# Solve levels of a delta-rule attention: the transposed inverse by VectorE's 32x32 block transpositions, compact w, query rests on GpSimd

## The diff under test

In the inversion, z was updated at each level by its own matmuls (`level_z` on TensorE) and an addition on VectorE; the first t was made by 16 TensorE transpositions and a ScalarE copy. Now t alone is updated by matmuls, and z is written by one VectorE transposition of 32x32 blocks of the whole tile (`level_z` on VectorE, levels 0 to 3), and so is the first t, the other way round. The last level's off-diagonal 32x32 corner doesn't stay in its block, so VectorE transposes it into `corner`, and two matmuls with constant shift matrices bring it to the other rows (`move_z`); ScalarE copies it as before. The tile w holds only the 32 columns in use (64x32 instead of a block-diagonal 128x128 for each head): one VectorE instruction over 128 partitions masks it instead of two over 64, it needs no clearing, and the matmuls of `level_t` have 32 columns instead of 64. Apart from that, the low part of the queries moves from VectorE to GpSimd; to that end ScalarE first scales the queries in place (`query_up`), one more ScalarE instruction.

```diff
 # GpSimd
+        def query_rests(u):
+            pool.wait_ge(q_high, u + 1)
+            tt(kq[u % KQ][:, 1, :, 1, :], qf[u % 2][:], kq[u % KQ][:, 0, :, 1, :], ALU.subtract).then_inc(q_rest, 1)
...
             if live(g):
                 beta_rests(g)
+                query_rests(g)
             if live(f):
                 z_odd(f)
 # ScalarE
+        def query_up(u):
+            act.wait_ge(q_in[u % 2], 16 * (u // 2 + 1))
+            copy(qf[u % 2][:], qf[u % 2][:], UP).then_inc(q_up, 1)
         def query(u):
...
-            copy(kq[u % KQ][:, 0, :, 1, :], qf[u % 2][:], UP).then_inc(q_high, 1)
+            copy(kq[u % KQ][:, 0, :, 1, :], qf[u % 2][:]).then_inc(q_high, 1)
-        def first_t(u):
...
         def last_z(u):
-            act.wait_ge(z_prod[u % 2], levels_of(u, NL - 1))
-            copy(odd(z[u % ZS], NL - 1), odd_even(whole_(za[u % 2]), NL - 1)[:, :, :, 1, :]).then_inc(z_last, 1)
+            act.wait_ge(z_moved, u + 1)
+            copy(z[u % ZS][:, :, C // 2:C], moved(u)).then_inc(z_last, 1)
 # VectorE
-        def query(u):
...
+        def first_t(u):
+            dve.wait_ge(z_first, u + 1)
+            need(dve, zl_prod, u - TS + 1)
+            nc.vector.transpose(flat(t[u % TS]), flat(z[u % ZS])).then_inc(t_first, 1)
-        def level_w(u, l, r):
+        def level_w(u, l):
             dve.wait_ge(w_prod[u % 2], levels_of(u, l))
...
-            to = odd_even(w[l][r:r + C, :, r:r + C], l)[:, :, :, 0, :]
-            tt(to, odd_even(whole_(ta[u % 2]), l)[r:r + C, :, :, 0, :], keep[r:r + C], ALU.mult).then_inc(w_ready[u % 2], 1)
+            to = w[l][:].rearrange("p h (m s) -> p h m s", s=LEVELS[l])
+            tt(to, odd_even(whole_(ta[u % 2]), l)[:, :, :, 0, :], keep, ALU.mult).then_inc(w_ready[u % 2], 1)
         def level_z(u, l):
-            dve.wait_ge(z_prod[u % 2], levels_of(u, l))
-            to = odd(z[u % ZS], l)
-            tt(to, odd_even(whole_(za[u % 2]), l)[:, :, :, 1, :], to, ALU.add).then_inc(z_ready[u % 2], 1)
+            dve.wait_ge(t_ready[u % 2], levels_of(u, l))
+            nc.vector.transpose(flat(z[u % ZS]), flat(t[u % TS])).then_inc(z_ready[u % 2], 1)
+        def last_corner(u):
+            dve.wait_ge(t_ready[u % 2], levels_of(u, NL - 1))
+            need(dve, z_moved, u)
+            nc.vector.transpose(corner[:], t[u % TS][:, :, 0:C // 2]).then_inc(corner_made, 1)
...
             if live(y):
-                level_w(y, 2, 0)
-                level_w(y, 2, C)
+                level_z(y, 1)
+                level_w(y, 2)
             if live(n):
+                last_corner(n)
                 r_full(n)
...
+            if live(f):
+                first_t(f)
 # TensorE
-        def first_t(u):
...
-            for h in range(H):
-                for r in SIDES:
-                    last = nc.tensor.transpose(tile(out, r, h), z[u % ZS][r:r + C, h, :], ident[r:r + C, :])
...
         def level_t(u, l):
...
-                    last = mm(tile(ta[u % 2], r, h), z[u % ZS][r:r + C, h, :], w[l][r:r + C, h, r:r + C],
+                    last = mm(half_of(tile(ta[u % 2], r, h), l, 0), z[u % ZS][r:r + C, h, :], w[l][r:r + C, h, :],
                               start=False, stop=True, skip_group_check=True)
-        def level_z(u, l):
-            if l == NL - 1:
-                mm(half_of(za[u % 2], l, 1), identh[:], half_of(z[u % ZS][:].rearrange("p h c -> p (h c)"), l, 1),
-                   start=True, stop=False, skip_group_check=True)
-            for h in range(H):
-                last = mm(za[u % 2][:, h * C:h * C + C], w[l][:, h, :], z[u % ZS][:, h, :],
-                          start=l < NL - 1, stop=True, skip_group_check=True)
-            last.then_inc(z_prod[u % 2], 1)
+        def move_z(u):
...
+            mm(moved(u), lift[:], corner[:], start=True, stop=False, skip_group_check=True)
+            mm(moved(u), stay[:], z[u % ZS][:, :, C // 2:C], start=False, stop=True, skip_group_check=True).then_inc(z_moved, 1)
```

More of the change, by code:

```diff
@@ L162, in attention @@
     kq = copies("kq", KQ - 2, [P, 2, HP, 2, P], F16)
-    w = copies("w", 1, [P, H, P], F16)
+    nh = copies("n_high", 2, [P, H, C], F16)
     kf, qf = copies("k_in", 2, [P, H, D]), copies("qT_in", 2, [P, HP, P])
@@ L173, in attention @@
     nd = copies("n_diag", NS_, [P, H, P], F16)
-    w += copies("w_more", NL - 1, [P, H, P], F16)
-    nh = copies("n_high", NS_, [P, H, C], F16)
+    w = copies("w", NL, [P, H, C // 2], F16)
+    nh += copies("n_high_more", NS_ - 2, [P, H, C], F16)
+    corner = m.sb("corner", [P, H, C // 2], F16)
+    lift, stay = m.sb("lift", [P, P], F16), m.sb("stay", [P, P], F16)
     kbp = copies("kb_pair", KB, [P, 2, H, C], F16)
@@ L214, in attention @@
     flipped, kT = m.sem("flipped"), m.sem("kT")
-    q_high, q_rest = m.sem("q_high"), m.sem("q_rest")
+    q_up, q_high, q_rest = m.sem("q_up"), m.sem("q_high"), m.sem("q_rest")
     na_prod, na_masked = m.sem("na_prod"), m.sem("na_masked")
@@ L219, in attention @@
     t_prod, t_ready = m.sems("t_prod"), m.sems("t_ready")
-    z_prod, z_ready = m.sems("z_prod"), m.sems("z_ready")
+    z_moved, z_ready = m.sem("z_moved"), m.sems("z_ready")
     z_last = m.sem("z_last")
@@ L229, in attention @@
     norm_in, beta_in = m.sems("norm_keys_in", len(GROUPS)), m.sem("beta_in")
-    w_cleared = m.sem("w_cleared")
+    t_first, corner_made = m.sem("t_first"), m.sem("corner_made")
     squared, summed, rooted = m.sem("norm_squared"), m.sem("norm_summed"), m.sem("norm_rooted")
@@ L250, in odd, with flat @@
         return odd_even(ap[:], l)[r, h, :, 1, :]
+    def flat(a):
+        return a[:].rearrange("p h c -> p (h c)")
     def half_of(a, l, e):
@@ L267, in slot, with moved @@
         return side[r:r + C, bank, n * P:n * P + (2 * D if wide else D)]
+    def moved(u):
+        return za[u % 2][:, 0:H * C // 2].rearrange("p (h c) -> p h c", c=C // 2)
     def turned(bank):
@@ L274, in levels_of @@
         return (u // 2) * NL + l + 1
-    def turns_of(u, l):
-        return (u // 2) * (NL + 1) + l + 2
     def adds_of(u, l):
@@ L360, in more_constants @@
                 select(a[:], ALU.not_equal, one_, 0, [[-1, P]], 1)
+            for a, down in ((lift, C // 2), (stay, 0)):
+                fill(a[:], 0.0)
+                for r in SIDES:
+                    at = r + C // 2 - down
+                    select(a[:, at:at + C // 2], ALU.not_equal, 1.0, -(r + C // 2), [[-1, C // 2]], 1)
             pool.sem_inc(consts, 1)
@@ L473, in norm_roots @@
             nc.scalar.activation(root[:, norm_columns(i)], squares[:, norm_columns(i)], ACT.Sqrt, scale=0.25).then_inc(rooted, 1)
-        def clear_w(l):
-            a = w[l][:].rearrange("p h c -> p (h c)").bitcast(F32)
-            copy(a, zero.broadcast_to(list(a.shape))).then_inc(w_cleared, 1)
+        def query_up(u):
+            act.wait_ge(q_in[u % 2], 16 * (u // 2 + 1))
+            copy(qf[u % 2][:], qf[u % 2][:], UP).then_inc(q_up, 1)
         def query(u):
-            act.wait_ge(q_in[u % 2], 16 * (u // 2 + 1))
             need(act, y_prod, u - KQ + 1)
-            copy(kq[u % KQ][:, 0, :, 1, :], qf[u % 2][:], UP).then_inc(q_high, 1)
+            act.wait_ge(q_up, u + 1)
+            copy(kq[u % KQ][:, 0, :, 1, :], qf[u % 2][:]).then_inc(q_high, 1)
         def key_T(u, i):
@@ L502, in a_highs @@
             copy(ah[u % AS][:], na[u % 2][:, :, 1, :]).then_inc(a_high, 1)
-        def first_t(u):
-            act.wait_ge(t_prod[u % 2], turns_of(u, -1))
-            copy(t[u % TS][:], ta[u % 2][:, 0:H * C // 2].bitcast(F16).rearrange("p (h c) -> p h c", c=C))\
-                .then_inc(t_ready[u % 2], 1)
         def turn(u, l):
-            act.wait_ge(t_prod[u % 2], turns_of(u, l))
+            act.wait_ge(t_prod[u % 2], levels_of(u, l))
             copy(even(t[u % TS], l), odd_even(whole_(ta[u % 2]), l)[:, :, :, 0, :]).then_inc(t_ready[u % 2], 1)
         def last_z(u):
-            act.wait_ge(z_prod[u % 2], levels_of(u, NL - 1))
-            copy(odd(z[u % ZS], NL - 1), odd_even(whole_(za[u % 2]), NL - 1)[:, :, :, 1, :]).then_inc(z_last, 1)
+            act.wait_ge(z_moved, u + 1)
+            copy(z[u % ZS][:, :, C // 2:C], moved(u)).then_inc(z_last, 1)
         def z_rests(u):
@@ L558, in scalar @@
         nc.scalar.activation(one_root, one_root, ACT.Sqrt)
-        clear_w(0)
-        clear_w(1)
         norm_squares(0)
-        clear_w(2)
         norm_roots(0)
-        clear_w(3)
-        clear_w(4)
         for j in bodies:
@@ L576, in scalar @@
                 values(1)
+            if live(g):
+                query_up(g)
             if live(x):
@@ L605, in scalar @@
                 n_diags(f, 0)
-                first_t(f)
             if g == 0:
@@ L653, in norms @@
                     nc.vector.reciprocal(rnorm[:, norm_columns(i)], b).then_inc(normed, 1)
-        def query(u):
-            dve.wait_ge(q_high, u + 1)
-            stt(out=kq[u % KQ][:, 1, :, 1, :], in0=qf[u % 2][:], scalar=UP, in1=kq[u % KQ][:, 0, :, 1, :],
```

(88 more changed lines are left out.)

## What the kernel has to compute

```python
def _attn_ref(q, k, v, beta):                  # (4, 8, 768, 48)
    k_n = k / (np.linalg.norm(k, axis=-1, keepdims=True) + 1e-06)
    state = np.zeros((B, H, D, D), dtype=np.float32)
    for t in range(S):
        kt, vt, bt = (k_n[:, :, t], v[:, :, t], beta[:, :, t, None])
        y[:, :, t] = np.einsum('bhd,bhde->bhe', q[:, :, t], state)
        v_old = np.einsum('bhde,bhd->bhe', state, kt)
        state = state + bt[:, :, :, None] * np.einsum('bhd,bhe->bhde', kt, vt - v_old)
    return y

x = _attn_ref(q, k, v, beta)                   # as (batch, sequence, 8 * 48)
x = _moe_ref(x, ...)    # ReLU, normalisation, mixing over the sequence, gate, output weights
return _moe2_ref(x, ...)  # rotation by an angle, mixing over the sequence, ReLU layer
```

## The kernel as it stood

| what | value |
|---|---|
| median of 3 runs | 878.7 us (877.48 to 882.26) |
| the profiled execution's own time | 883.29 us |
| its span | 881.6 us |
| TensorE matmul busy | 823.5 us (93%) |
| VectorE busy | 581.1 us (66%) |
| ScalarE busy | 437.6 us (50%) |
| GpSimd busy | 310.8 us (35%) |
| chain that ended last, TensorE's share | 80% |
| from 450 us to the end (dense stages), TensorE busy | 424.95 us |

### Profiler output for the unedited kernel

One profiled execution on the slowest core, in us unless ns is written; L12 is line 12 of the kernel. 1 busy time (PEld: TensorE's weight loads), 2 busy tenths in 40 slices (PEclk: granted clock), 3 DMA queues, 4 the chain that ended last, 5 costly groups with the idle time before them and its releaser, 6 DMA issues.

```text
span 881.6 us, 31481 instructions
## 1 busy us (share of the span) xinstructions
PE 823.5 (93%) x13728; PEld 766.2 (87%) x13728; DVE 581.1 (66%) x1116; ACT 437.6 (50%) x832; POOL 310.8 (35%) x366
## 2 busy tenths in 40 slices
PE   2798989898999899899999999999999999999998
PEld 1677878787888788779999999999998999999997
DVE  6887989878889888757616426336455844736534
ACT  5776767767767676447124124234344433334331
POOL 7785758776758572204100000000022121121220
PEclk9899999989999998899999999999999999999999
DMA  8113121112121100301000000001410000100101
GB/s 298 57 44 123 35 64 44 54 33 64 34 64 47 52 25 23 119 7 51 1 0 1 1 1 0 0 0 64 170 38 0 21 35 1 54 1 1 54 1 55
DMA packets 21682, 38.28 MB, mean 43 GB/s; under 512 B 1840, under 2 KB 15664, under 8 KB 21552
## 3 DMA queue, kind: packets, MB, share of 16 engines
q1 hardware_dynamic: 21552, 36.35, 12.4%
HBM read 31.56 MB, written 4.72 MB: 41 GB/s over the span
## 4 chain that ended last, share of the span: by engine, by line
PE 80%; DVE 7%; issue 6%; ACT 3%; POOL 3%; DMA 1%; SPq 0%; DVEq 0%; ACTq 0%; POOLq 0%
PE dense_ps L1105 16%; PE dense_ps L1107 16%; PE dense_ps L1106 16%; PE t_ps L876 4%; PE front_ps L840 4%; PE z_ps L885 4%; PE t_ps L863 3%; PE front_ps L827 2%; PE side_ps L943 2%; PE side_ps L985 2%; PE t_ps L872 1%; PE extra_ps L997 1%; PE t_ps L852 1%; PE side_ps L968 1%; PE side_ps L952 1%
## 5 line engine op out<-in xcount | busy, mean ns | idle before, releaser
L1306 POOL TENSOR_TENSOR vn_f<-vn_f 128x384 f32<-128x384 f32 x24 | 24.5, 1020 | 390.0 <-ACT vn_f L1351 390.0
L1105 PE MATMUL dense_ps<-w_spatial_pair,vn_pair 128*128 128x384 f32 x336 | 112.3, 334 | 0.0
L1107 PE MATMUL dense_ps<-w_spatial_pair,vn_pair 128*128 128x384 f32 x336 | 112.3, 334 | 0.0
L1106 PE MATMUL dense_ps<-w_spatial_pair,vn_pair 128*128 128x384 f32 x336 | 112.2, 334 | 0.0
L678 DVE TENSOR_TENSOR w_more<-t_ps,ident_band_lower 64x256 f16<-64x256 f32 x192 | 80.3, 418 | 20.8 <-PE t_ps L863 17.6
L465 ACT ACTIVATE t<-t_ps 128x512 f16<-128x512 f16 (+1 forms) x144 | 59.8, 416 | 33.1 <-PE t_ps L876 31.1
L1544 DVE TENSOR_TENSOR vn_pair<-vn_f,vn_pair 128x384 fp32r<-128x384 f32 x48 | 31.7, 662 | 58.6 <-ACT vn_pair L1313 58.6
L1105 PEld LDWEIGHTS dense_ps<-w_spatial_pair,vn_pair 128*128 128x128 f32 x336 | 63.1, 188 | 0.1
L1106 PEld LDWEIGHTS dense_ps<-w_spatial_pair,vn_pair 128*128 128x128 f32 x336 | 63.1, 188 | 0.0
L1107 PEld LDWEIGHTS dense_ps<-w_spatial_pair,vn_pair 128*128 128x128 f32 x336 | 63.1, 188 | 0.0
L1480 DVE BATCH_NORM_STATS2 stats<-v_u_f 128x6 f32<-128x512 f32 x24 | 16.7, 694 | 62.6 <-ACT v_u_f L1371 62.4
(11 more groups left out here) (225 smaller groups left out, 2616.5 us busy)
## 6 DMA issues: line engine op xcount, KB each, us to landing
qT_in<-in_q SPq DMA_DIRECT2D x24, 256.0 KB, 3.6
k_in<-in_k SPq DMA_DIRECT2D x24, 192.0 KB, 3.3
v_in<-in_v SPq DMA_DIRECT2D x24, 192.0 KB, 2.4
outT<-g_f SPq DMA_DIRECT2D x6, 576.0 KB, 3.2
w_spatial_f<-in_w_spT SPq DMA_DIRECT2D x3, 768.0 KB, 7.4
w_in_f<-in_k SPq DMA_DIRECT2D x3, 576.0 KB, 7.9
x_f<-in_k SPq DMA_DIRECT2D x3, 576.0 KB, 10.1
w_in_f<-in_w_in SPq DMA_DIRECT2D x1, 1536.0 KB, 7.6
```

What stands on the lines that cost most here:

```text
L1105: mm(out, lhs(LO), rhs(HI), start=first, stop=False)
L1106: mm(out, lhs(HI), rhs(LO), start=False, stop=False)
L1107: return mm(out, lhs(HI), rhs(HI), start=False, stop=last)
L1306: tt(ta[:, r], ta[:, r], xt[:, r], ALU.mult).then_inc(zr_full, 1)
```

## Timing with the edit

Faster: a run takes 2.7% less time than it did.

| kernel | median | range | ratio to the kernel before (95% interval) |
|---|---|---|---|
| changed | 858.09 us | 855.92 to 860.39 | 0.973 (0.9693 to 0.9767), before 879.14 us |
| changed, on another chip | 857.44 us | 855.46 to 860.77 | 0.9669 (0.9609 to 0.9728), before 885.92 us |

The change saves 21 us on the first chip and 28 us on the second. The time of 858 us lies inside the forecast range of 823 to 865 us, 15 us above the likeliest value. The ratios are estimated from all the runs and are not the quotients of the two medians, which are 0.976 and 0.968. The two traced executions are 27.4 us apart, since the one of the kernel before was 4 us slower than its median and the one of the changed kernel 2 us faster.

A forecast was written before the change was run, and what follows sets the result against it. The prediction took TensorE to bound the attention, with VectorE becoming the second limit. TensorE's 1.8 us less a body was cut to 1.5 us, 36 us over 24 bodies, giving 843 us, 8 times in 10 between 823 and 865 us.

The forecast's parts named there:

- the likeliest value: Whole kernel: predicted time of 843 us, 8 times in 10 between 823 and 865 us.
- TensorE bounds the kernel before: Attention body: TensorE busy 13.5 of about 14.7 us and most of the chain; VectorE close behind with 12.8 us.
- VectorE becomes the second limit: Attention body: VectorE loses 4.9 us and gains 4.0 us, needing 12.0 us, at worst 14.2 us, which shortens the gain.
- The query work fits into GpSimd's and ScalarE's spare time: Attention body: query rest on GpSimd and further scaling on ScalarE fit, as both engines have 4.4 us to spare.
- TensorE needs 1.8 us less a body: TensorE in attention: 1.8 us removed, at most 0.4 us back, perhaps 0.4 us from halved columns; 12.9 us a body remain.
- A transposition costs 0.73 us, at worst 1.14 us: VectorE in attention: 128x512 transposition scaled from 549 ns for 384 elements; all together 4.0 us a body, 6.3 us if slowed.
- The way to the slower side: Slowed 1.14 us transpositions delay VectorE's next masking: bodies of 15.1 us, 889 us; chance of slower by over 0.5%: 0.05.
- A body of 13.2 us, 1.5 us less, 24 times: Attention: each body falls from about 14.7 to 13.2 us, over 24 bodies 36 us; dense stages don't change.
- that allowance: Attention body: with two engines near 12 to 13 us, the gain was taken as 1.5 us instead of TensorE's 1.8 us.

The follow-up runs named there:

- the transposition part alone: The changed kernel with the query rests back on VectorE and the query scaling back inside ScalarE's one copy: 872.37 us, ratio 0.988 to the kernel before.
- the query part alone: The kernel before with only the query rests moved to GpSimd and the queries scaled in place by ScalarE: 880.91 us, ratio 0.9983.

## Afterwards

### Why the prediction was right in direction and range, and 15 us off in size

**The main cause.** The kernel became faster (858.1 against 879.1 us, ratio 0.973; on a second chip 857.4 against 885.9 us, ratio 0.967) because the forty matmuls a unit that updated z left TensorE, which set the pace of the attention, and because VectorE was relieved in the same step. With forty idle matmuls of the same shapes put back and nothing else, the kernel took 880.4 against 884.6 us, ratio 0.9949: over four fifths of the gain was gone. At full clock a body of the attention, the stretch from one unit's Newton step to the next, took 14.16 us before, 12.69 us after and 13.74 us with those matmuls back. What the compact w and the transpositions each contribute wasn't measured apart.

**TensorE bounds the kernel before: right.** Moving only the query rests off VectorE left the time the same (ratio 0.9983, interval 0.9954 to 1.0011).

**VectorE becomes the second limit: right, and worth more than it looked.** The forecast had VectorE's busy time fall from 12.8 to 12.0 us a body; in full-clock bodies it fell from 12.57 to 11.41 us. With the query rests back on VectorE, and all the rest of the change kept, the kernel took 872.4 us, ratio 0.988; over half of the gain was gone, though the same move is worth nothing without the shorter TensorE list. The two parts together save 1.47 us a full-clock body, the transposition part alone 0.53 us, the query part alone none. One more transposition of 0.7 us on VectorE made a full-clock body 0.66 us longer; in the whole time (864.2 us, ratio 0.982) the cost is less certain. The chain of waits says the same. Read in stretches of 20 and 30 us from 60 to 360 us, it holds 11 us of VectorE's work before and 18 to 19 us after. It holds 6 us with the idle matmuls, 45 us with one more transposition and 53 us with the query rests back.

**The query work fits into GpSimd's and ScalarE's spare time: right for GpSimd, not wholly for ScalarE.** No instruction waited for GpSimd's query rest. ScalarE's added scaling of 0.52 us stands on that same chain 8 times in one trace of the changed kernel and 6 times in the other.

**TensorE needs 1.8 us less a body: right in the sum, by two terms that cancel.** The sum took away the transpositions for the first t (0.44 us), the extra matmul of the last z (0.21 us) and five groups of eight matmuls for z at 0.23 us each. It gave back up to 0.4 us for the corner and counted a further 0.4 us for halving the columns of 80 matmuls. The corner measured 0.39 us. The halved columns gave next to nothing: sixteen such matmuls stood at 0.37 us in the chain with 64 columns and at 0.35 us with 32, so 80 give 0.1 us. The groups for z, on the other hand, were worth more than their price, which came from one of the two cheap ones. The other four of the same body stood in the chain of the kernel before like this (start us, us, what):

```profile
200.00 0.34 PE z_ps L885 x8
...
203.46 0.34 PE z_ps L885 x8
...
205.78 0.34 PE z_ps L885 x8
...
208.35 0.23 PE z_ps L885 x8
```

That makes 1.48 us for the five in place of 1.15 us, and 1.8 us net in all. One term was 0.3 us too high and another 0.3 us too low, which is luck. Such pieces are also an upper bound. Put back, forty idle matmuls stood in the chain of two full-clock bodies with 1.59 us each, and the body grew by 1.05 us only. Of the 1.47 us that a full-clock body lost, TensorE's busy time gave 1.16 us and its idle time 0.31 us; why that view gives less than the pieces isn't shown.

**A transposition costs 0.73 us, at worst 1.14 us: the lower bound was right.** It measured 0.69 to 0.70 us for 512 columns and 0.42 us for 256, a slope of 1.05 ns a column. By the Trainium skill, "Vector Engine (DVE) Microarchitecture Reference", section 3.8 on the reshape front-end, the transposition is pipelined to sustain one element per cycle per lane; the slope agrees with a rate of about one element per ns, which is as far as these rows show it. The way to the slower side needed transpositions that are held up beside GpSimd. These two rows, the query rest on VectorE before and the transpositions after (minimum, median and maximum in ns), bear on why it stayed away:

```profile
L657 DVE SCALAR_TENSOR_TENSOR kq<-qT_in,kq x16: 681/912/1407, 11.3 to 313.5; 128x512 f16<-128x512 f32 x16
```

```profile
L685 DVE STREAM_TRANSPOSE z<-t x96: 647/700/711, 32.7 to 355.1; 128x512 f16<-128x512 f16 x96
```

The query rest reads two tensors from SBUF and took up to twice its minimum; the transposition reads one and never took over 0.71 us, with GpSimd busy most of the time. The Trainium skill, "GPSIMD Engine Reference", section 1 (Specifications), names contention on the SBUF interfaces shared with VectorE for VectorE instructions with two SBUF inputs or in a 2-port mode; the rows agree with that, and no run here isolates it.

**A body of 13.2 us, 1.5 us less, 24 times: right for a body, wrong for the sum.** The forecast took 0.3 us off TensorE's 1.8 us for VectorE as the second limit. Nothing was worked out for that allowance, and it came out. The 14.7 us it started from held one body of lower clock; at full clock the lengths are 14.16 and 12.69 us, the same difference. The step that failed is that this difference holds for the whole attention.

In the first trace of the changed kernel the first 20 bodies took 266.6 us against 296.0 us, 1.47 us a body less, those of lower clock included. The last three took 42.5 us against 39.3 us: they ran at a granted clock of 0.68, 0.72 and 0.63, where the kernel before had 1.00, 0.79 and 1.00. That is 26.3 us in place of the 34.5 us of 23 bodies, and the difference of 8 us is these three. For the very last body this is no accident of one execution. In all four traces of kernels without the z matmuls it ran at a clock of 0.62 to 0.78 and took 12.0 to 13.1 us. In all four traces with those matmuls, real or idle, it ran at 0.96 to 1.00 and took 10.5 us.

The other bodies vary more. In the first trace of the changed kernel 9 of 23 bodies were below full clock and together took 16.6 us over the trace's full-clock mean, in the second 13 with 20.8 us. In the one trace of the kernel before there were 6 with 15.7 us, and with one more transposition 7 with 7.9 us. But the mean granted clock of every timed execution is known, traced or not, apart from those of the kernel before in the first comparison. In the eight of the changed kernel it was 0.962 to 0.978, with a mean of 0.970; in 32 of the kernel before on two chips it was 0.971 to 0.990, with a mean of 0.981. So the changed kernel is granted less clock. Within a kernel, over 79 such executions of all the kernels, 0.01 less clock goes with about 4.7 us more. By that the difference of 0.011 is worth about 5 us, an estimate from these times and clocks, out of the 8 to 15 us by which the 21 to 28 us measured fall short of the 36 us expected. What lowers the clock stays open. The mean was 0.971 with the idle matmuls back, 0.969 with the query rests back on VectorE and 0.982 with both back. The kernel before with the query rests moved alone had 0.984.

### What to carry to other kernels

Where two engines are each busy for about 90% of a software-pipelined body, work taken off one gives little before the other is relieved as well: here the two parts gave 0.5 and 0 us a body by themselves and 1.5 us together. Price removed matmuls by what the chain of waits holds for them, but read every group of a body and not one of them (0.23 and 0.34 us stood side by side here), and take the result as an upper bound. Don't count on narrower outputs for small tiled matmuls without a row that shows it. The block transposition with its one SBUF input kept its 0.70 us beside a busy GpSimd, and was a good trade for TensorE work where its output layout (32x32 blocks) is what is needed. It isn't free, since a further one was paid in full once VectorE was the second limit. A saving read from bodies at full clock also needs a term for the clock, which can eat part of it.

### What the runs showed of the hardware

The granted clock fell behind short stalls of TensorE, and what was lost was several times the stall. In the changed kernel TensorE stood still for 1.13 us after 251.9 us; these are stretches of 1.5 us there (columns as in the views of bodies):

```profile
250.50:252.00 1.50, 1.40 (x69) 1.20 (x67) 1.50 (x4) 0.88 (x3) 1.50 (x2) 1.00 0.64 188
252.00:253.50 1.50, 0.47 (x17) 0.46 (x18) 0.60 (x2) 1.50 (x4) 1.19 (x2) 1.00 0.45 150
253.50:255.00 1.50, 1.50 (x56) 1.29 (x52) 1.13 (x2) 1.07 (x4) 0.72 (x1) 0.64 0.15 51
255.00:256.50 1.50, 1.50 (x44) 1.33 (x38) 1.50 (x3) 0.54 (x2) 1.25 (x3) 0.50 0.00 0
...
262.50:264.00 1.50, 1.50 (x50) 1.39 (x50) 0.86 (x3) 0.87 (x2) 1.50 (x3) 0.50 0.00 0
264.00:265.50 1.50, 1.50 (x36) 1.11 (x34) 1.42 (x3) 1.22 (x3) 0.70 (x1) 0.94 0.06 16
```

From about 254 to 264 us the clock is at 0.50, the lower level of 1.2 GHz, with TensorE busy throughout; that body took 16.07 us against 12.69 us at full clock. The kernel before shows the same behind a stall of 1.19 us after 217.96 us:

```profile
217.50:219.00 1.50, 0.46 (x23) 0.34 (x22) 1.35 (x3) 1.46 (x4) 0.00 (x0) 1.00 0.00 0
219.00:220.50 1.50, 1.35 (x56) 1.25 (x57) 0.43 (x2) 0.00 (x0) 1.39 (x3) 0.90 0.06 11
220.50:222.00 1.50, 1.50 (x31) 1.42 (x28) 0.85 (x2) 0.49 (x1) 1.50 (x3) 0.50 0.00 0
```

A stall of that length isn't always followed by a fall. In the same trace TensorE stood still for 1.14 us after 287.51 us, and the body around it kept its clock:

```profile
284.40:299.37 14.97, 13.30 (x469) 11.68 (x470) 12.53 (x28) 10.25 (x22) 9.37 (x12) 1.00 0.17 49
```

What holds TensorE in these stalls is put down to "issue", time in which it waited for nothing that the profile shows, and wasn't traced further.
